# Retention, experts and a rational layer on one core: low parts of the output weights on VectorE, gates gathered by slot, last tile whole

**Trace summary.** How to read it: one execution, slowest core, us unless ns; L and a number is a source line. 1 busy time by engine, 2 the same in 40 slices (tenths; PEclk the granted TensorE clock), 3 DMA queues, 4 the chain that set the end, 5 groups by cost and what they waited for, 6 DMA issues and landing times. The chain is left out here.

```text
span 539.3 us, 9055 instructions
## 1 busy us (share of the span) xinstructions
PE 511.8 (95%) x3296; PEld 440.8 (82%) x3296; DVE 435.9 (81%) x823; ACT 328.0 (61%) x524; POOL 99.5 (18%) x99
## 2 busy tenths in 40 slices
PE   7998979999999999987999898999999999999994
PEld 6887869999999999977787676888888888888883
DVE  3678878896786876975699999988798988888793
ACT  2576746585575575754568584667565657565651
POOL 3533432383110110033000422003000002000002
PEclk9999999999999999988999999999999999999999
DMA  9999973997847649530400000002000001000001
GB/s 193 224 283 214 281 258 100 374 336 229 289 163 267 212 165 313 186 126 1 159 2 0 0 2 0 1 0 80 1 1 0 1 0 42 38 0 1 0 1 78
DMA packets 61004, 62.31 MB, mean 116 GB/s; under 512 B 41377, under 2 KB 41889, under 8 KB 60962
## 3 DMA queue, kind: packets, MB, share of 16 engines
q1 hardware_dynamic: 57346, 54.56, 33.0%
q0 software_dynamic: 2496, 6.84, 3.7%
q10 hardware_dynamic: 1120, 0.35, 0.3%
HBM read 55.43 MB, written 6.32 MB: 114 GB/s over the span
## 5 line engine op out<-in xcount | busy, mean ns | idle before, releaser
L951 DVE TENSOR_TENSOR T<-raw,T 128x1024 fp32r<-128x1024 f32 x60 | 73.9, 1261 | 24.8 <-ACT T L945 24.8
L945 ACT ACTIVATE T<-raw 128x1024 fp32r<-128x1024 f32 x60 | 60.5, 1068 | 27.9 <-PE yrows L1055 27.9
L1048 PE MATMUL up_low<-x2H,T 128*128 128x512 f32 x172 | 67.5, 393 | 4.5 <-DVE pa L1708 3.4
L1049 PE MATMUL up_low<-xsL,T 128*128 128x512 f32 x172 | 67.5, 392 | 0.0
L1050 PE MATMUL up_low<-x2H,T 128*128 128x512 f32 x172 | 66.9, 389 | 0.0
L1675 ACT ACTIVATE sq<-up_low 128x512 f32<-128x512 f32 x43 | 25.5, 593 | 58.4 <-PE up_low L1050 58.2
L1695 DVE SCALAR_TENSOR_TENSOR wa<-sq,coef,wa 128x512 f32<-128x512 f32 (+1 forms) x49 | 36.1, 736 | 27.3 <-ACT wa L1677 27.3
L1687 ACT ACTIVATE rc<-wa,cst 128x512 f32<-128x512 f32 (+1 forms) x49 | 35.1, 717 | 31.2 <-DVE wa L1695 28.5
L1769 POOL DMA_INDIRECT out_dram<-xs,rec x12 | 12.9, 1071 | 196.1 <-ACT xs L1757 192.7
L1054 PE MATMUL middle<-hHL,T 128*128 128x448 f32 x128 | 43.4, 393 | 3.1 <-DVE hHL L1127 3.1
L1048 PEld LDWEIGHTS up_low<-x2H,T 128*128 128x128 f32 x172 | 32.3, 188 | 13.4 <-issue 5.9
(11 more groups left out here) (216 smaller groups left out, 1343.7 us busy)
## 6 DMA issues: line engine op xcount, KB each, us to landing
raw<-in_moe_w_dram SPq DMA_DIRECT2D x14, 2048.0 KB, 9.7
raw<-in_moe_w_dram SPq DMA_DIRECT2D x8, 512.0 KB, 4.7
w_out_raw<-in_moe_w_out_dram SPq DMA_DIRECT2D x4, 1024.0 KB, 9.2
qin<-in_q_dram SPq DMA_DIRECT2D x12, 256.0 KB, 5.4
kin<-in_k_dram SPq DMA_DIRECT2D x12, 256.0 KB, 5.5
vin<-in_v_dram SPq DMA_DIRECT2D x12, 256.0 KB, 5.8
xbuf<-xt SPq DMA_DIRECT2D x12, 256.0 KB, 3.8
w_in_raw<-in_moe_w_in_dram SPq DMA_DIRECT2D x1, 2048.0 KB, 7.9
```

What stands on the lines that cost most here:

```text
L945: e.activation(WT[w][:, 0, cols], raws[par][:, w, cols], ACT.Copy).then_inc(r.wH[w], 1)
L951: e.tensor_tensor(WT[w][:, 1, cols], raws[par][:, w, cols], WT[w][:, 0, cols].bitcast(F32), ALU.subtract).then_inc(r.wL[w], 1)
L1048: nc.tensor.matmul(out_, aL, bH, start=start, stop=False)
L1049: nc.tensor.matmul(out_, aH, bL, start=False, stop=False)
```

**Old kernel.**

| what | value |
|---|---|
| time, median of three runs | 540.23 us (540.23 to 542.34) |
| the profiled execution: its own time, its span | 541.07 us, 539.3 us |
| PE, DVE, ACT, POOL busy | 511.8, 435.9, 328.0, 99.5 us |
| PE busy and granted clock, 75 to 90 us (into the experts) | 12.57 of 15 us, 0.89 |
| the same, 240 to 255 us (last expert) | 11.90 of 15 us, 0.78 |
| the same, 300 to 330 us (first block) | 25.91 of 30 us, 1.00 |
| DVE busy, 300 to 330 us | 30.00 of 30 us |
| split of 128x1024 weights: DVE low part, ACT high part | 1261 ns, 1068 ns |

**Computes.**

```python
# 1: retention, 2 x 8 heads, 768 steps, 64 numbers per head
state = gamma * state + k_t^T v_t;   y_t = scale * q_t @ state
# 2: one expert of 8 per token, 512 -> 1024 -> 512
e = argmax(x @ w_gate);  gate = softmax(x @ w_gate)[e]
out = gate * (relu(x @ w1[e]) @ w2[e])
# 3: rational layer, 512 -> 2048 -> 512
h = out @ w_in
g = (a0 + a1 h + a2 h^2 + a3 h^3) / (1 + |b0||h| + |b1| h^2 + 1e-6)
result = g @ w_out
```

**Change tried.** Rows are stored without their gates. The gates go to memory in one transfer, each expert's slots gather theirs (`pool_gates`), and ScalarE multiplies the gathered rows by them (`act_weigh`); the first expert's output is multiplied instead, by a row of gates that a small product spreads over the partitions (`dve_spread`, `pe_scale0`, `dve_scale0`). All three low parts of the late rows are made by GpSimd. All low parts of `w_out` are made by VectorE: the first two quarters behind the last expert but one and after the last, the others in tiles 8, 10, 13 and 15 of the first block; the late parts of `w_in` are split a tile or two earlier, and the next block's inputs in tiles 11 to 14. The last tile is computed whole, and of its four output sums three close first and the fourth after them. The fallback for crowded experts is changed to match; it is left out here.

```diff
-            if t <= NT - LAST:
-                e.activation(xt[t % 2][:, :], rows_bank(t)[:, :], ACT.Copy).then_inc(s_x, 1)
-                return
-            e.wait_ge(s_gt, 2 * t + 2)
-            gate = gate_all[:, t:t + 1]
-            e.activation(xtH[t - (NT - LAST)][:, :], rows_bank(t)[:, :], ACT.Copy, scale=gate).then_inc(s_xh, 1)
-            if t == NT - 1:
-                e.wait_ge(s_xd, 1)
-            e.activation(xt[t % 2][:, :], rows_bank(t)[:, :], ACT.Copy, scale=gate).then_inc(s_xs, 1)
-
-        def act_scale(t):
-
-            e = nc.scalar
-            e.wait_ge(s_x, t + 1)
-            e.wait_ge(s_gt, 2 * t + 2)
-            e.activation(xt[t % 2][:, :], xt[t % 2][:, :], ACT.Copy, scale=gate_all[:, t:t + 1]).then_inc(s_xs, 1)
-            if t == NT - LAST:
-                e.wait_ge(s_xs, t + 1)
-                e.activation(xtH[0][:, :], xt[t % 2][:, :], ACT.Copy).then_inc(s_xh, 1)
+            e.activation(xt[t % 2][:, :], rows_bank(t)[:, :], ACT.Copy).then_inc(s_x, 1)
...
-            wait(e, s_gs, t)
-            e.activation(ex[:, :], lg_all[:, t, :], ACT.Exp, scale=-1.0, bias=mx_all[:, t:t + 1]).then_inc(s_ex, 1)
+            wait(e, s_gs, t - 1)
...
+        def pool_gates(x, dst, s_gate):
+
+            e = nc.gpsimd
+            e.wait_ge(s_gd, 32)
+            for s, n in enumerate(ROWS):
+                c = x * ST + s
+                e.indirect_dma_start(dst[0:n, s:s + 1], None, gdram[:, :],
+                                     bass.IndirectOffsetOnAxis(ap=index[0:n, c:c + 1], axis=0)).then_inc(s_gate, 16)
+
+        def act_weigh(r, i, par):
+
+            e = nc.scalar
+            e.wait_ge(r.xd, (i * 2 + (par + 1)) * (NMAIN * 16))
+            e.wait_ge(r.gd, (i * 2 + par) * (NMAIN * 16))
+            for s, n in enumerate(ROWS):
+                e.activation(xd[0:n, s, :], xd[0:n, s, :], ACT.Copy, scale=gate_of[par][0:n, s:s + 1]).then_inc(r.xg, 1)
+
+        def dve_spread():
+
+            e = nc.vector
+            e.wait_ge(s_g0, 16 * NMAIN)
+            e.memset(causal, 1.0).then_inc(s_spread, 1)
+            for s, n in enumerate(ROWS):
+                a = s * P
+                e.tensor_scalar(spread[0:n, a:a + n], ident[0:n, 0:n], gate0[0:n, s:s + 1], None, ALU.mult).then_inc(s_spread, 1)
+
+        def pe_scale0():
+
+            e = nc.tensor
+            e.wait_ge(s_spread, 1 + NMAIN)
+            for s, n in enumerate(ROWS):
+                a = s * P
+                last = e.matmul(bank[6][:, a:a + n], causal[0:n, :], spread[0:n, a:a + n], start=True, stop=True)
+            last.then_inc(s_full, 1)
+
+        def dve_scale0():
+
+            e = nc.vector
+            e.wait_ge(s_full, 1)
+            e.tensor_copy(scale0[:, :], bank[6][:, 0:W]).then_inc(s_scale0, 1)
+
         def pool_low_rows(i):
...
-            e.wait_ge(s_xs, t + 1)
+            e.wait_ge(s_x, t + 1)
             e.wait_ge(s_xh, i + 1)
...
-            e.wait_ge(r.xd, (i * 2 + (par + 1)) * (NMAIN * 16))
+            e.wait_ge(r.xg, (i * 2 + par) * NMAIN)
...
+                if isinstance(i, int) and i * 2 + par == 1 and g == 1:
+                    e.wait_ge(s_scale0, 1)
...
+                if m == 1 and isinstance(i, int) and i + par == 0:
+                    pe_scale0()
...
+            if isinstance(i, int) and i + par == 0:
+                e.tensor_tensor(yt[b][:, :, :], down_pair[b][:, :, 0:W], yt[b][:, :, :], ALU.add).then_inc(s_scale0, 1)
+                e.wait_ge(s_scale0, b + 2)
+                e.tensor_tensor(xs[:, m:m + n, bass.ds(start, W)], yt[b][:, :, :],
+                                scale0[:, None, :].to_broadcast([P, 2, W]), ALU.mult).then_inc(r.ys, n)
+                return
...
-                for c in range(2, WC):
-                    act_hH(r, i, par, c)
+                act_hH(r, i, par, 2)
+                act_weigh(r, *following(i, par))
+                act_hH(r, i, par, 3)
...
-        def pool_wout_ready(r, c):
-
-            e = nc.gpsimd
+        def dve_wout_ready(r, c, part):
+
+            e = nc.vector
             e.wait_ge(r.woH, c + 1)
-            cols = slice(c * OQ, (c + 1) * OQ)
+            cols = slice(c * OQ + part * OQ // 2, c * OQ + (part + 1) * OQ // 2)
...
             act_hH(r, i, par, 2)
-            act_wout_ready(ready, 1)
             act_hH(r, i, par, 3)
             act_win_ready(ready, 0)
+            act_win_ready(ready, 1)
             act_yt(r, i, par, 0, 2)
...
             dve_win_ready(ready, 0)
             start = dve_start(r, i, par)
+            dve_win_ready(ready, 1)
             dve_y(r, i, par, 0, 2, start)
-            dve_win_ready(ready, 1)
             for kk in range(2):
                 dve_x2L_ready(ready, kk)
             for m in range(2, KD):
                 dve_y(r, i, par, m, 1, start)
                 dve_x2L_ready(ready, m)
+            dve_wout_ready(ready, 1, 1)
 
...
-            if n == LASTN:
-                for half in range(2):
-                    c = piece(n, half)
-                    for kk in kks:
-                        cols = slice((FT // 2 - 1) * P, FT // 2 * P)
-                        last = three(h_bank(n, half)[:, c], win[0][1][:, kk, cols], win[1][1][:, kk, cols], x2H[bk % 2][:, kk, c],
-                                     xsL[:, kk, block_cols(bk)][:, c], kk == 0, kk == KD - 1)
-                    last.then_inc(s_m1, 1)
-                return
...
             for n in (LASTN - 2, LASTN - 1):
                 e.wait_ge(s_g, n + 1)
-                for s in range(TB // 2):
+                for s in range(TB if n == LASTN - 2 else TB - 1):
                     step(n, s)
             e.wait_ge(s_g, LASTN + 1)
-            for s in range(TB // 2):
+            for s in range(TB - 1):
                 step(LASTN, s).then_inc(s_m2, 1)
-            e.wait_ge(s_g, LASTN + 2)
-            for s in range(TB // 2, TB):
-                for n in (LASTN - 2, LASTN - 1):
-                    step(n, s)
-                step(LASTN, s).then_inc(s_m2, 1)
-
-        def act_terms(n, half=0):
-
...
-        AHEAD = 8
+        AHEAD = 11
...
-            if n in (4, 8):
-                act_win_late(n // 4 + 1)
-            elif n in (6, 10):
-                act_wout_late((n + 2) // 4)
+            if n in (3, 5):
+                act_win_late((n + 1) // 2)
+            elif n in (7, 9):
+                act_wout_late((n - 3) // 2)
...
-            if n in (5, 6):
-                dve_win_late(2, n - 5)
-            elif n in (9, 11):
-                dve_win_late(3, (n - 9) // 2)
+            if n in (4, 5):
+                dve_win_late(2, n - 4)
+            elif n in (7, 9):
+                dve_win_late(3, (n - 7) // 2)
+            elif n in (8, 10):
+                dve_wout_late(2, (n - 8) // 2)
+            elif n in (13, 15):
+                dve_wout_late(3, (n - 13) // 2)
...
-            store_x(NT - 2)
             e.wait_ge(main.xd, 16 * NMAIN)
             store_x(NT - 1)
+            e.wait_ge(s_gt, 2 * NT)
+            e.dma_start(gdram[1:NTOK + 1, :].rearrange("(t p) o -> p (t o)", p=P), gate_all[:, :],
+                        allow_slow_non_contiguous=True).then_inc(s_gd, 16)
             e.wait_ge(main.xd, 16 * NMAIN * 2)
...
-            for x in range(1, 3):
-                pool_x_gather(main, x)
+            pool_x_gather(main, 1)
+            pool_gates(1, gate_of[1], main.gd)
+            pool_gates(0, gate0, s_g0)
             pool_clear()
+            pool_x_gather(main, 2)
+            pool_gates(2, gate_of[0], main.gd)
             pool_order()
             for x in range(3, E):
                 pool_x_gather(main, x)
+                pool_gates(x, gate_of[x % 2], main.gd)
             n = crowded(e)
-            for c in range(OREADY):
-                pool_wout_ready(ready, c)
-
-            def redo():
-                for c in range(OREADY):
-                    pool_wout_ready(again, c)
-            spilled(e, n, pool_general, redo)
-            for c in range(OREADY, 4):
-                for part in range(2):
-                    pool_wout_late(c, part)
+            spilled(e, n, pool_general, lambda: None)
             e.wait_ge(s_rec, 16)
...
-            act_experts(main, act_last_step, lambda: act_wout_ready(ready, 0))
+            def act_next_to_last():
+                for c in range(OREADY):
+                    act_wout_ready(ready, c)
...
-            dve_experts(main, dve_last_step, dve_behind_first)
+            def dve_next_to_last():
+                for part in range(3):
+                    dve_wout_ready(ready, part // 2, part % 2)
```

More of the change, by code:

```diff
@@ L61, in build_program @@
     LAST = 3
+    gdram = nc.dram_tensor("gdram", (NTOK + 1, 1), F32, kind="Internal").ap()
     table = nc.dram_tensor("table", (NTOK, 4), U32, kind="Internal").ap()
@@ L106, in build_program @@
         crowd = sb(ctx, "crowd", [P, 1], I32)
+        gate0 = sb(ctx, "gate0", [P, NMAIN])
+        gate_of = [sb(ctx, f"gate_of{i}", [P, NMAIN]) for i in range(2)]
```

(168 more changed lines are left out.)

20 lines of the change are left out of this document (8 added, 12 removed).

**Effect.** The kernel now needs 1.1% more time.

The changed kernel takes 546.82 us (546.62 to 547.69, three runs) where the kernel before takes 540.23 us: ratio 1.0114, 95% interval 1.0083 to 1.0145. It is slower by 1.1%. The profiled execution took 547.69 us, with a span of 545.6 us.

What follows compares the result with a forecast made beforehand. The prediction took TensorE, busy 95% of the span, to bound the kernel. Last expert 7, first block 3, start 2 and tail 2, less 1 for the gates' round trip, made 13 us, so 527.5 us, between 522 and 534.

Steps and rivals of the forecast that it cites:

- the round trip of the gates through memory: At the first expert: the gates' way through memory may cost 1 us, the only loss in the sum.
- The strongest way to a slower kernel: Expert loop: `act_weigh` ahead of the last hidden group, seven gathers each 2.21 us late, 15 us lost, 542.5 us; slower 0.04.
- The last expert: Last expert: GpSimd subtractions of 4.57 us stretch VectorE work and TensorE waits; moving the pieces to VectorE gives back 7 us.
- The 2.0 us wait that was to stay: Last expert: the earlier wait for `hs` is left, because ScalarE now starts the expert about 1 us later.
- The first block: First block: four GpSimd pieces stretch VectorE operations; TensorE's waits there come to 6 us, 3 us expected back.
- The start: Before the experts: TensorE waits 2.21 us for `xtL`, which waits for a gate; without gates 2 us are counted.
- The tail: Tail: the second half's wait of 0.75 us and the one before it go, counted as 2 us.
- The sum: Whole kernel: 7 + 3 + 2 + 2 - 1 = 13 us gained, so 527.5 us.

**Why the prediction was wrong.**

**The main cause.** The forecast was 527.5 us and the kernel took 546.82 us, because the gates' way through memory costs about 18 us, not the 1 us that the forecast gave it. With the whole change but that way, the kernel takes 529.05 us. So 546.82 - 529.05 = 17.8 us is what gathering gates by slot costs (18.2 us by the spans of the two traces), and it turns a gain of about 11 us (13 us beside the kernel before in the same group of runs) into a loss of 6.6 us. By the traces 15.5 us of it arise ahead of the second expert (its up product starts at 120.93 us instead of 105.43 us, and at 104.57 us in the kernel before), 1.4 us in the six steps behind it, and 1.2 us at the end of the program.

**How the 15.5 us come about.** The last gates are known at 87.5 us, the store is issued at 87.57 us and lands at 97.87 us, two gathers of gates are issued by 100.05 us and used at 105.60 us, and the weighed rows reach TensorE at 106.99 us, 12.2 us after it had come to the end of the first expert's up product. From there to the second expert's up product TensorE takes 13.9 us instead of 11.0 us, for the better part because it first runs at its lower clock (0.50 granted from 100 to 110 us, a matmul of 0.72 us and then 0.60 us instead of 0.38 us). The store held up the gathered rows as well: their last gather, issued at 87.58 us, landed 11.4 us after its issue; it landed 3.2 us after it in the kernel before, and 4.0 us after it beside the store in fewer packets that comes next. So TensorE, ready at 94.8 us, would have waited some 4 us for the rows alone, an estimate from these times.

Each link was shortened by itself or on top of another. With the same 6 KB sent in 128 packets of 48 bytes instead of 1536 of 4 bytes, the store lands 3.9 us after its issue, the wait falls to 7.1 us and the time to 540.69 us. With the next weights also held back until the gates have landed, the gathers are used 1.5 us after their last issue instead of 5.2 us, the wait falls to 2.3 us and the time to 536.42 us; what is left above 529.05 us is, by the traces, 3.8 us ahead of the second expert, the longer steps and the longer end. With the gates computed 6 us sooner and the store of 1536 packets the wait falls to 4.8 us and the time to 541.26 us: the store lands 3.2 us sooner, and the gathers, hardly behind any weight load now, are used 1.5 us after their last issue instead of 5.5 us. Without any transfer of gates there is no wait, and the time is 530.96 us.

Between 88 and 91 us the queue of the store sent 1552 packets, and from there to 97.8 us none, so by this trace the long part, some 7 us, comes after the packets were sent; what it is, the trace doesn't show. The Trainium skill, page "DMA: Bandwidth & Descriptors", section "Specifications", says that below 512 bytes the engine reads, modifies and writes. No run here shows that step; packets of 4 and of 48 bytes both lie below the bound and landed in 10.3 us and 3.9 us, so the bound alone doesn't tell them apart. Number and size of the packets changed together, and no run parts the two. The same page's cost formula (about 2 us and the bytes over the bandwidth; section "Anatomy of one DMA — SWDGE (gpsimd) path") would make some 2 us of 6 KB, an estimate. It is fitted to transfers that GpSimd issues, and SyncE's store with its 10.3 us shows that it can't be carried over to this one.

**Point by point.**

- "At the first expert the round trip of the gates through memory may cost 1 us": this is the step that failed. The mechanism was seen, its size was not: the term went in as a guess, where the links (gates known, store landed, gathers issued and landed, rows weighed) had to be added up against the moment at which TensorE needs the rows: 93.6 us in the kernel before, 94.8 us now. The change also puts the last three gates behind the last weight piece of that stretch: they were known at 77.6 us before and are at 87.5 us now. So the whole round trip had 6 to 7 us to fit into, and the store alone took 10.3 us.
- "The strongest way to a slower kernel" was that `act_weigh` stands in order ahead of the last hidden group and that each of seven gathers comes late by 2.2 us. The place was right, the dose wrong: the first came late by 12.2 us, and the six steps behind it cost 0.24 us each. A chance of 0.04 for slower was far too small for a new dependence on memory whose length nobody had measured.
- The last expert was to give 7 us back. It gave 6.8 us (30.0 to 23.2 us): the low-part operation takes 0.62 us instead of 3.17 us once no GpSimd subtraction runs beside it, and the wait of 3.10 us is 0.6 us. The 2.0 us wait that was to stay fell to 0.8 us.
- The first block was to give 3 us back. The third stage up to its last tile, which holds it, gave 5.4 us (256.4 to 251.0 us), although VectorE took over 5 us of work: the stretched operations of 1452 ns went back to 764 ns, and the waits of TensorE there nearly all went.
- The start was to give 2 us back and gave none: the first expert's up product began at 82.94 us before and at 83.14 us after. The wait for `xtL` is gone, but TensorE now waits 2.3 us for the gather of the early rows, which lands at 79.8 us although it was issued 2.5 us sooner. This end was hidden behind the other.
- The tail was to give 2 us back, for two waits that are 1.65 us together, and gave 0.5 us with the gates' way left out (21.8 to 21.3 us). TensorE waits 0.57 us instead of 0.90 and 0.75 us, but the first sums now close later and together, so GpSimd's four issues of outputs, 1.28 us apart, stand behind one another and the last one ends the kernel. With the gathers of gates in the program 1.2 us come on top: 545.6 - 539.77 = 5.8 us from the last issue to the end of the span, against 527.4 - 522.82 = 4.6 us without gates.
- The sum: 14 us of gains were forecast, and without the gates' way the span fell by 11.9 us (539.3 to 527.4 us). That this comes so near is in part luck: the first block gave more than was counted, and start and tail less. The sum itself is off by 0.3 us, as 540.23 - 13 is 527.2 us and not 527.5 us.

**What to carry to other kernels.**

A value that used to be applied where it was computed, on the chip, and now goes through memory puts a chain on the path: write down when its last part is known, when the store lands, when the gathers are issued and land, and compare that with the moment the consumer needs it. Send few and larger packets (here 128 instead of 1536 took the landing from 10.3 to 3.9 us), issue the large loads behind the small gathers, and measure such a chain before giving it a small number. Where GpSimd subtracts two tiles beside VectorE, look at VectorE's own operations: if the same form takes two to five times as long, moving the work to VectorE can be cheaper than the overlap.

**What the runs showed of the hardware.**

- A VectorE operation with two inputs in SBUF can stand still while a GpSimd subtraction runs. The one that began at 247.08 us, during a subtraction that ended at 249.77 us, ended at 250.25 us, 0.5 us after it; alone it takes 0.62 us. The Trainium skill, page "GPSIMD Engine Reference", section "Specifications", says that GpSimd shares its SBUF interfaces with VectorE and that the two contend when the VectorE instruction has two inputs in SBUF; the trace agrees with its 3.17 us beside 0.62 us, and with the operation ahead of it in the kernel before, which has one input in SBUF and one from TensorE's output and took its usual time inside the same subtraction:

```profile
246.35 0.62 DVE L1121 TENSOR_TENSOR hs<-up_high,hs 128x448 f32<-128x448 f32 x1 [1.65 <-ACT hHL L1115]
```

- It isn't always VectorE that is held: in the first block, inside a subtraction that began at 295.52 us, two operations with both inputs in SBUF took their usual 0.67 us at 295.99 and 296.60 us. That subtraction took 4.0 us, the next one, of the same form, 2.8 us.
- A store of 1536 single numbers landed 10.3 us and, issued 6 us sooner, 13.2 us after its issue; the same 6 KB in 128 packets landed 3.9 us after it.
- Small gathers issued by GpSimd were used 5.2 us after their last issue with weight loads issued 0.4 us ahead of the first of them, and 1.5 us after it with the loads held back.
- The last part of the program, from the last output issue to the end of the span, is 5.8 us in all four kernels with the 16 gathers of gates and 4.6 to 4.7 us in the three without them, the kernel before among them (534.64 to 539.3 us). Why the gathers lengthen it, no run shows.
